# Windowed attention and two feed-forward layers: the attention's value products move, on TensorE, to stand right behind a later step's scores

## The edit

Heads 16 to 31 have their values four steps after their scores in place of three, the groups 4 to 7 their global values five steps after the burst in place of three. From step 15 on TensorE takes the values of a step behind its scores (and behind global scores and global values), before the transposes, the up product and the down product; they stood between the up and the down product. The loads of V, the stores of the global rows and the load of them for LayerNorm go with the global values. VectorE's code is unchanged; its read-outs sit in the step of the values as before, so those of heads 16 to 31 come one step later and those of the groups 4 to 7 two.

```diff
-VALUES_AT = {score_step(a) + 3: a for a in range(PAIRS)}
+VALUES_AT = {score_step(a) + 3 + (a >= 2 * HEADS): a for a in range(PAIRS)}
...
-G_VALUES_AT = {burst_step(G) + 3: G for G in range(NGROUPS)}
+G_VALUES_STEP = [burst_step(G) + (3 if G < NGROUPS // 2 else 5) for G in range(NGROUPS)]
+G_VALUES_AT = {G_VALUES_STEP[G]: G for G in range(NGROUPS)}
...
-                return p - 2 if p < SLOTS else 7 + p if p < 6 else burst_step((p - SLOTS) // 2) + 4
+                return p - 2 if p < SLOTS else 7 + p if p < 6 else G_VALUES_STEP[(p - SLOTS) // 2] + 1
...
-                if s - 4 in BURST_AT:
-                    store_global(BURST_AT[s - 4])
+                if s - 1 in G_VALUES_AT:
+                    store_global(G_VALUES_AT[s - 1])
...
-                if s == burst_step(NGROUPS - 1) + 4:
+                if s == G_VALUES_STEP[NGROUPS - 1] + 1:
                     load_xg()
...
                 if s in BURST_AT:
                     global_scores(BURST_AT[s])
-                if s in TRANSPOSED_AT:
+                beside_scores = s >= U0
+                if s in TRANSPOSED_AT and not beside_scores:
                     transposes(TRANSPOSED_AT[s])
                 if s in G_VALUES_AT:
                     global_values(G_VALUES_AT[s])
+                if s in VALUES_AT and beside_scores:
+                    values(VALUES_AT[s])
+                if s in TRANSPOSED_AT and beside_scores:
+                    transposes(TRANSPOSED_AT[s])
                 if 0 <= s - U0 < N1 + N2:
                     up(s - U0)
...
                 for use in extras(s):
                     extra_transposes(use)
-                if s in VALUES_AT:
+                if s in VALUES_AT and not beside_scores:
                     values(VALUES_AT[s])
                 if 0 <= s - 1 - U0 < N1 + N2:
                     down(s - 1 - U0)
```

## The program it belongs to

```python
# attention: 4 batches x 8 heads, 512 local and 32 global tokens, head width 64, window 32
s_g = scale * q_g @ k_all.T                      # global queries see all 544 keys
out_g = softmax(s_g) @ v_all
s_ll = where(abs(i - j) <= 32, scale * q_l @ k_l.T, -1e9)
s_l = concat([scale * q_l @ k_g.T, s_ll])        # local queries: global keys and a window
out_l = softmax(s_l) @ concat([v_g, v_l])
x = heads side by side, 4 x 576-row layout       # 4 x 544 rows of 512
# layer 1
xn = (x - mean) / sqrt(var + 1e-6) * g_ln
x = x + relu(xn @ w_ch1) @ w_ch2                 # 512 -> 2048 -> 512
# layer 2
h = relu(x @ w_in)                               # 512 -> 1024
c = conv over 3 neighbouring tokens of h
out = (h * sigmoid(c)) @ w_out                   # 1024 -> 512
```

## Baseline

| | before |
|---|---|
| median of 3 runs | 712.15 us |
| lowest and highest | 710.71 and 712.19 us |
| the profiled execution's own time | 712.39 us |
| its span in the profile | 710.5 us |
| TensorE matmul (PE) busy | 685.8 us, 97% |
| VectorE (DVE) busy | 313.6 us, 44% |
| ScalarE (ACT) busy | 234.1 us, 33% |
| GpSimd (POOL) busy | 132.3 us, 19% |
| chain of waits that ended last, by engine | PE 91%, DVE 3%, issue 2%, ACT 2%, DMA 2% |
| granted TensorE clock, mean | 0.993 |

### Its profile

How to read it: one execution, slowest core, us unless ns; L and a number is a source line. 1 busy time by engine, 2 the same in 40 slices (tenths; PEclk the granted TensorE clock), 3 DMA queues, 4 the chain that set the end, 5 groups by cost and what they waited for, 6 DMA issues and landing times.

```text
span 710.5 us, 14229 instructions
## 1 busy us (share of the span) xinstructions
PE 685.8 (97%) x5913; PEld 591.5 (83%) x5914; DVE 313.6 (44%) x808; ACT 234.1 (33%) x514; POOL 132.3 (19%) x90
## 2 busy tenths in 40 slices
PE   7769999999999999999999999999999999999997
PEld 3546878787878899989999988888889999999997
DVE  3678635443544344111222222132276666666663
ACT  4545543334343233221232311111043334233333
POOL 0033300000000014221324310202022222222222
PEclk9979999999999999999999999999999999999999
DMA  9589555344511226417147953335423213031011
GB/s 319 218 346 372 200 184 190 137 153 169 182 61 34 91 75 188 139 60 220 61 107 203 255 142 94 119 131 183 126 89 111 71 33 120 2 102 50 1 51 51
DMA packets 84417, 96.60 MB, mean 136 GB/s; under 512 B 11904, under 2 KB 66432, under 8 KB 84352
## 3 DMA queue, kind: packets, MB, share of 16 engines
q1 hardware_dynamic: 83264, 92.52, 40.0%
q10 hardware_dynamic: 1088, 3.15, 1.3%
HBM read 66.04 MB, written 29.62 MB: 135 GB/s over the span
## 4 chain that ended last, share of the span: by engine, by line
PE 91%; DVE 3%; issue 2%; ACT 2%; DMA 2%; SPq 0%; POOL 0%; ACTq 0%; DVEq 0%
PE u_ps L600 39%; PE y_ps L600 27%; PE s_ps L600 16%; PE t_ps L646 5%; PE o_ps L600 3%; DMA two<-in_kq 2%; DVE w_raw L917 1%; ACT e_sb L1014 1%; DVE bst L885 0%; DVE conv_h L952 0%; POOL hb L1180 0%; PE u_ps L646 0%; DVE gated L959 0%; ACT probs L1036 0%; SPq L437 0%
## 5 line engine op out<-in xcount | busy, mean ns | idle before, releaser
L935 DVE SCALAR_TENSOR_TENSOR hb<-u_ps,hb 128x384 fp32r<-128x384 f32 (+1 forms) x48 | 28.9, 602 | 177.0 <-ACT hb L1080 177.0
L600 PE MATMUL u_ps<-xc,w_hi 128*128 128x438 f32 x320 | 89.8, 362 | 0.0
L600 PE MATMUL u_ps<-xn,w_hi 128*128 128x256 f32 x448 | 85.4, 288 | 0.0
L952 DVE SCALAR_TENSOR_TENSOR conv_h<-relu_h,conv_sb,conv_h 128x436 f32<-128x436 f32 x80 | 82.2, 1028 | 2.8
L1080 ACT ACTIVATE hb<-u_ps 128x384 fp32r<-128x384 f32 (+1 forms) x48 | 25.3, 527 | 176.4 <-PE u_ps L600 176.4
L1180 POOL TENSOR_TENSOR hb<-gated,hb 128x436 fp32r<-128x436 f32 x40 | 47.9, 1199 | 156.4 <-ACT hb L1110 156.4
L1165 POOL TENSOR_TENSOR w_lo<-w_raw,w_hi 128x1024 fp32r<-128x1024 f32 x22 | 52.5, 2386 | 126.8 <-ACT w_hi L1070 126.8
L600 PEld LDWEIGHTS u_ps<-xn,w_hi 128*128 128x128 f32 x448 | 70.8, 190 | 6.1 <-issue 3.3
L600 PE MATMUL u_ps<-xb,w_hi 128*128 128x384 f32 (+1 forms) x256 | 72.2, 363 | 0.0
L600 PE MATMUL u_ps<-xn,w_lo 128*128 128x256 f32 x224 | 63.2, 282 | 0.0
L600 PEld LDWEIGHTS u_ps<-xc,w_hi 128*128 128x128 f32 x320 | 60.2, 189 | 3.2
(11 more groups left out here) (110 smaller groups left out, 1257.8 us busy)
## 6 DMA issues: line engine op xcount, KB each, us to landing
vv<-in_vx SPq DMA_DIRECT2D x16, 1040.0 KB, 8.9
two<-in_kq SPq DMA_DIRECT2D x15, 656.0 KB, 6.2
w_raw<-in_wall SPq DMA_DIRECT2D x18, 512.0 KB, 3.7
y_parts<-yT SPq DMA_DIRECT2D x16, 512.0 KB, 3.9
xn_parts<-xn SPq DMA_DIRECT2D x14, 512.0 KB, 3.7
xb<-xn_parts SPq DMA_DIRECT2D x14, 512.0 KB, 6.8
y_first<-y_sb SPq DMA_DIRECT2D x17, 256.0 KB, 3.7
yl<-y_first SPq DMA_DIRECT2D x17, 256.0 KB, 4.2
```

The source lines that it names most:

```text
L600: return nc.tensor.matmul(out, lhsT, rhs, start=start, stop=stop)
L935: v.scalar_tensor_tensor(out=lo, in0=u_ps[n % 2][:, 0:width], scalar=0.0, in1=hi.bitcast(f32), op0=ALU.max, op1=ALU.subtract).then_inc(hlo ...
L952: v.scalar_tensor_tensor(out=cv, in0=h[:, n:CN + n], scalar=conv_sb[:, f, n:n + 1], in1=cv, op0=ALU.mult, op1=ALU.add).then_inc(cv_ok, 1)
```

## Measured

Slower: a run takes 0.82% more time than it did.

| | before | after |
|---|---|---|
| median | 712.15 us (5 runs) | 717.57 us (5 runs) |
| lowest and highest | 710.71 and 712.52 us | 714.69 and 718.61 us |
| ratio of the times | | 1.0082, 95% interval 1.0069 to 1.0096 |
| the profiled execution's own time | 712.39 us | 714.69 us |
| its span in the profile | 710.5 us | 712.9 us |

The change makes the kernel slower by 0.8%, 5.4 us. The profiled execution of the changed kernel was its fastest, so the two traces differ by only 2.4 us.

What follows compares the result with a forecast made beforehand. The prediction took TensorE to bound the kernel, so that the time between its products counts. It summed 712.15 - 3.7 + 3.8 + 1.0 to about 713.3 us, between 709.3 and 716.5.

Steps and rivals of the forecast that it cites:

- 3.7 us gained at switches between block shapes: Values behind scores: 0.15 us saved for each of some 20, 0.17 us for each of four later global values.
- 3.8 us lost in steps 36, 44 and 52: Next head's values behind global values wait for VectorE's read-out of the shared bank: 1.1 us, 1.6 in step 44.
- 1.0 us lost in steps 16, 24 and 25: Consecutive heads' values come before the previous read-out is over: another 1 us lost.
- 1.1, 1.6 and 1.1 us: Waits in steps 36, 44, 52, laid on step 50: values 1.1 us late, 1.6 in step 44 behind a LayerNorm row.

Runs made afterwards that it cites:

- the first trace: The changed kernel's first profiled execution, against the kernel before: 714.69 us, span 712.9 us; a second trace of the same kernel had span 714.8 us.

## Review

### Why the prediction was wrong

The forecast was 713.3 us, 1.2 us slower, made of three terms: 3.7 us gained at switches between block shapes, 3.8 us lost in steps 36, 44 and 52, where a head's values now stand right behind a group's global values in the same PSUM bank o_ps, and 1.0 us lost in steps 16, 24 and 25, where a head's values follow those of another head one step earlier. The time was 717.57 us, 5.4 us slower and above the range's end of 716.5.

**The main cause.** The values stand ahead of the up product now, and TensorE takes its list in order; where the one o_ps bank has not been read out, the whole up product waits behind them. This happens at two places. One is step 16, the second step that attention shares with layer 1: with steps 15 and 16 alone put back to the old order the kernel took 712.11 us (718.83 for the changed kernel beside it), and the kernel before with only these two steps in the new order took 716.01 us, not 711.13, that is 4.9 us more. The other is steps 36, 44 and 52: with those three alone put back the kernel took 711.13 us, and its trace has them 3.8 to 5.1 us shorter. With both put back it took 708.66 us, 0.4% under the kernel before (711.41).

**The gain was right, in its mechanism and its size.** It was put at 3.7 us. Steps 18 to 62 took 195.53 us before and 191.78 with the waits removed: 3.8 us, some 0.2 us for each head's values (7.51 in place of 7.72 us for two steps with one head's values). With the same later steps but the values in their old place the time was the old one (711.68 against 711.13 us), so it is the neighbourhood of the scores that gains.

**The step that failed: 1.0 us for steps 16, 24 and 25.** The term has no working in the prediction. Step 24 grew by 0.1 us and step 25 by nothing. Step 17 started 3.25 us late in the first trace, by what step 16 lost, and 2.4 us were still lost at the start of step 18; by the medians steps 15 and 16 alone cost 4.9 us. What sets it apart is what lies between one head's values and the next. VectorE reads head 8's values out only behind the low part of the up product of step 15, and that needs ScalarE's high part, which needs the end of that product. In steps 24 and 25 a down product, and in step 24 scores too, stand between that end and the next values. In step 16 nothing does: no down product precedes it yet, and it has no scores. The up product of step 15 ends at 55.52 us; ScalarE and VectorE of the changed kernel:

```profile
55.55 0.38 ACT L1086 ACTIVATE h_hi<-u_ps 128x256 fp32r<-128x256 f32 x1
...
55.97 0.43 DVE L941 SCALAR_TENSOR_TENSOR h_lo<-u_ps,h_hi 128x256 fp32r<-128x256 f32 x1 [0.84 <-ACT h_hi L1086]
...
56.71 0.42 DVE L873 TENSOR_TENSOR x_loc<-o_ps,rsum 128x256 f32<-128x256 f32 x1
```

and TensorE:

```profile
57.28 0.66 PE L601 MATMUL o_ps<-vv,probs 128*32 128x65 f32 x32 [1.76 <-DVE x_loc L873]
57.87 0.73 PE L601 MATMUL u_ps<-xn,w_hi 128*128 128x256 f32 x2
...
60.53 1.02 PE L647 MATMUL t_ps<-identf,ln_n 128*128 128x128 f32 x4
61.23 0.54 PE L601 MATMUL y_ps<-w_hi,h_hi 128*128 128x512 f32 x1
```

A busy VectorE is not what makes this wait, though it scales weights here for 2.6 us in most traces. In the kernel before with only steps 15 and 16 in the new order the scaling took 0.68 us and VectorE then stood idle for 3.50 us, and the wait was the same 1.76 us:

```profile
50.37 0.68 DVE L922 TENSOR_TENSOR w_raw<-w_raw,g_sb 128x512 f32<-128x512 f32 x1
...
57.21 0.43 DVE L940 SCALAR_TENSOR_TENSOR h_lo<-u_ps,h_hi 128x256 fp32r<-128x256 f32 x1 [3.50 <-ACT h_hi L1085]
...
58.52 1.10 PE L600 MATMUL o_ps<-vv,probs 128*32 128x65 f32 x32 [1.76 <-DVE x_loc L872]
```

The late engines can lengthen it: with steps 36, 44 and 52 put back it was 2.92 us, where the up product was over at 54.29 and ScalarE came to its high part at 55.50. In that trace step 17 starts at 62.78 us, as late as in the others, though TensorE has no idle stretch within the up product of step 15. The others with the new order have one of 1.0 to 2.4 us, with no releaser that the profile shows; its cause is open.

In the kernel before the read-out of head 8 was just as late; the timeline of its VectorE and TensorE:

```profile
56.12 0.42 DVE L935 SCALAR_TENSOR_TENSOR h_lo<-u_ps,h_hi 128x256 fp32r<-128x256 f32 x1 [0.59 <-ACT h_hi L1080]
...
56.85 0.42 DVE L867 TENSOR_TENSOR x_loc<-o_ps,rsum 128x256 f32<-128x256 f32 x1
```

```profile
54.66 0.50 PE L600 MATMUL u_ps<-xn,w_hi 128*128 128x256 f32 x2
...
56.18 0.60 PE L646 MATMUL t_ps<-identf,ln_n 128*128 128x128 f32 x4
57.42 0.66 PE L600 MATMUL o_ps<-vv,probs 128*32 128x65 f32 x32 [0.64 <-DVE x_loc L867]
```

It already made TensorE wait 0.64 us, behind the up product of step 16 and four transposes. A wait of TensorE at the moved instruction, in the trace of before, was the warning: whatever stood ahead of it would come behind it.

The values start at the same time (57.28 and 57.42), but the up product and the transposes are still to do. From values to the end of the step it was 2.20 us before (57.42 to 59.62) and is 5.59 us (57.28 to 62.87). Of the 3.39 us more, 1.79 is the up product and transposes at full clock (the same work takes 189.77 to 191.56 in step 45 of this trace).

**What was left out: the clock.** The prediction put low clock behind a wait at nothing. The other 1.6 us are that work at 1.2 GHz in place of 2.4: it takes 3.36 us (57.87 to 61.23). The stretch from 57 to 62 us, before and changed (length, busy time and count of PE, PEld, DVE, ACT and POOL, granted clock, DMA share, GB/s):

```profile
57.00:62.00 5.00, 3.75 (x78) 2.90 (x79) 4.93 (x10) 2.04 (x5) 3.14 (x2) 1.00 1.02 390
```

```profile
57.00:62.00 5.00, 4.72 (x51) 4.58 (x52) 3.29 (x3) 0.80 (x2) 2.32 (x1) 0.66 1.01 389
```

Ahead of it TensorE of the changed kernel had been idle for 1.14 us within the up product of step 15 and for 1.76 us before the values; in the kernel before no idle stretch there reached a microsecond, and the granted clock stayed at 2.4 GHz. All four traces with steps 15 and 16 in the new order show low clock around this wait (in the kernel before with only these two steps changed it began in the product of step 15, at 54.7 us, behind 2.38 us without a matmul). Of the four with the old order none shows it between 54 and 65 us, though in two of them, those with steps 15 and 16 put back, TensorE stood idle for 1.49 us inside head 8's values, with no releaser that the profile shows. The Trainium skill, TensorE: Matmul & The Clock Gate, section What's actually happening, says that half clock is the default and that activity releases it. The traces agree here: low clock comes behind idle stretches, and a wait of this kind can cost more than its length.

**Steps 36, 44 and 52: 3.8 us by luck.** The forecast laid them all on step 50: 1.1, 1.6 and 1.1 us. Against the same steps with the three put back, the first trace has 0.76, 2.24 and 0.77 us, 3.8 in all: two steps came out under the forecast and one over it. In step 44 the wait was 2.75 us where it was 0.91 in the other two, because VectorE comes to its row maxima late, having waited for GpSimd's inverse deviation:

```profile
181.52 1.01 POOL L1177 TENSOR_TENSOR rstd<-veps,minus_half 128x4 f32<-128x4 f32 x1 [68.64 <-DVE veps L907]
...
182.57 0.55 DVE L916 TENSOR_SCALAR ln_n<-x_loc,mv,rstd 128x512 f32<-128x512 f32 x1 [1.12 <-POOL rstd L1177]
...
184.20 0.54 DVE L916 TENSOR_SCALAR ln_n<-x_loc,mv,rstd 128x512 f32<-128x512 f32 x1
184.66 0.15 DVE L880 TENSOR_SCALAR rgsum<-o_ps 128x1 f32<-128x1 f32 x1
```

This delay of VectorE was in the kernel before too (1.12 us, at 181.87), where nothing of TensorE hung on it. Three traces have this wait of 2.75 us; in two of them low clock followed, and the step took 9.92 and 10.12 us in place of 8.57.

**The sum.** For the two profiled executions: 2.4 us lost by the start of step 18, 3.8 lost in the three steps, 3.8 gained, 2.4 in all, which is the difference of their spans (712.9 less 710.5). Two of the three terms stood at 3.8 and 3.7 in the forecast; the third stood at 1.0. The medians differ by 5.4 us, since the profiled execution of the changed kernel was its fastest. Of the 3 us that remain, low clock behind step 44 would be some 1.4, if the median execution had it, as two of three traces with that wait do. The start scatters too: step 18 starts between 62.73 and 64.81 us in the four traces with the old order in steps 15 and 16, and between 66.78 and 67.85 in the four with the new one. How much of the remainder that is stays open.

### What to carry to other kernels

Before an instruction is moved forward in an engine's list, look at what ends its wait in the old place: if that releaser comes later than the new place, everything that it overtakes inherits the wait. Check it at each unusual step (the first, where nothing stands between the releaser's source and the new place, and those with extra work on the releasing engine), not on one steady step; here some 20 moves gained 0.2 us each, and the four in steps 16, 36, 44 and 52 lost more than all of that. Adopt such an order step by step and leave the old one where the releaser is late: that kernel was 0.4% faster than before.

### What the runs showed of the hardware that was not expected

A wait of TensorE of 1.8 to 2.9 us can be followed by granted clock at 1.2 GHz while it is busy again: the products of step 16 took 3.36 us where 1.79 is their time at 2.4 GHz. Behind equal waits of 2.75 us in step 44 the clock fell in one execution (0.62 in the 4 us behind) and not in another (1.00), which is 1.35 us of that kernel's scatter (714.69 to 718.61 us in 5 runs, where the kernel before had 710.71 to 712.52). An idle stretch of 1.49 us at the start was not followed by low clock in either of the two traces that have it.

Small blocks of two row counts (64 and 128) can follow each other at 0.20 us; going back from the values to the transposes shows no gap.
